# Attention and two feed-forward layers on one core: order of two transfers on the DMA queue, and a PSUM copy in two halves

**Trace summary.** How to read it: one execution, slowest core, us unless ns; L and a number is a source line. 1 busy time by engine, 2 the same in 40 slices (tenths; PEclk the granted TensorE clock), 3 DMA queues, 4 the chain that set the end, 5 groups by cost and what they waited for, 6 DMA issues and landing times.

```text
span 660.6 us, 12196 instructions
## 1 busy us (share of the span) xinstructions
PE 649.4 (98%) x4028; PEld 640.0 (97%) x4028; DVE 400.7 (61%) x537; ACT 397.0 (60%) x740; POOL 401.7 (61%) x354
## 2 busy tenths in 40 slices
PE   8899999999999999999999999999999999999998
PEld 7799999999999999999999999999999999999997
DVE  8777877778778743878688767874433232223222
ACT  6888988888889888657465446764433222222220
POOL 6678796979787784989646455986344422222221
PEclk9999999999999999999999999999999999999999
DMA  6666666676566511322100001222211010001001
GB/s 173 174 173 190 188 169 187 169 214 171 160 171 182 149 52 42 83 64 81 49 0 0 0 16 49 81 64 64 64 65 64 17 48 0 0 0 48 1 1 48
DMA packets 35364, 57.31 MB, mean 87 GB/s; under 512 B 7467, under 2 KB 12662, under 8 KB 35318
## 3 DMA queue, kind: packets, MB, share of 16 engines
q1 hardware_dynamic: 35318, 56.72, 30.6%
HBM read 33.29 MB, written 2.40 MB: 54 GB/s over the span
## 4 chain that ended last, share of the span: by engine, by line
PE 96%; DVE 2%; issue 1%; DMA 0%; ACT 0%; DVEq 0%
PE py L603 10%; PE pH L588 10%; PE pH L587 10%; PE py L602 10%; PE py L601 10%; PE pH L586 10%; PE pm L503 6%; PE po L533 6%; PE ps L518 6%; PE ps L519 6%; PE po L534 6%; PE po L535 6%; DVE part_max L863 1%; DVE part_max L869 1%; DMA q_raw<-qT 0%
## 5 line engine op out<-in xcount | busy, mean ns | idle before, releaser
L1139 POOL TENSOR_TENSOR gl<-fg,gh 128x384 fp32r<-128x384 f32 x96 | 97.3, 1013 | 161.7 <-ACT gh L795 158.2
L970 DVE RECIPROCAL fr<-fd 128x384 f32<-128x384 f32 x48 | 122.5, 2551 | 19.5 <-ACT fd L780 18.8
L869 DVE TENSOR_REDUCE part_max<-pm 128x2 f32<-128x768 f32 x120 | 108.9, 907 | 39.1 <-PE pm L503 37.8
L587 PE MATMUL pH<-xl,win_h 128*128 (+1 forms) x384 | 128.3, 334 | 0.0
L588 PE MATMUL pH<-xh,win_l 128*128 (+1 forms) x384 | 128.3, 334 | 0.0
L586 PE MATMUL pH<-xh,win_h 128*128 (+1 forms) x384 | 128.3, 334 | 0.0
L603 PE MATMUL py<-gh,wout_l 128*128 128x384 f32 x384 | 128.3, 334 | 0.0
L601 PE MATMUL py<-gh,wout_h 128*128 128x384 f32 x384 | 128.3, 334 | 0.0
L602 PE MATMUL py<-gl,wout_h 128*128 128x384 f32 x384 | 128.3, 334 | 0.0
L1072 POOL TENSOR_TENSOR pl<-p,ph 128x576 fp32r<-128x576 f32 x64 | 91.3, 1434 | 39.2 <-ACT p L704 35.0
L698 ACT ACTIVATE ph<-ps 128x576 fp32r<-128x576 f32 x144 | 93.6, 650 | 29.5 <-PE ps L519 27.7
(11 more groups left out here) (86 smaller groups left out, 1248.4 us busy)
## 6 DMA issues: line engine op xcount, KB each, us to landing
kh<-k_hi SPq DMA_DIRECT2D x58, 144.0 KB, 3.2
w_raw<-w_in SPq DMA_DIRECT2D x32, 256.0 KB, 2.8
w_raw<-w_out SPq DMA_DIRECT2D x32, 256.0 KB, 2.6
q_raw<-qT SPq DMA_DIRECT2D x16, 288.0 KB, 3.1
k_pack<-kP SPq DMA_DIRECT2D x16, 288.0 KB, 3.3
v_raw<-v SPq DMA_DIRECT2D x16, 288.0 KB, 3.5
kl<-k_pack SPq DMA_DIRECT2D x32, 144.0 KB, 2.4
q<-q SPq DMA_DIRECT2D x16, 144.0 KB, 2.5
```

Of the source, the lines that this page charges most:

```text
L587: pe.matmul(out, hi, xb, start=False, stop=False)
L970: dve.reciprocal(fr[:, b, :], fd[:, b, :]).then_inc(r_ready, 1)
```

**Old kernel.**

| what | value |
|---|---|
| median of 3 runs | 662.45 us (662.03 to 662.56) |
| the profiled execution | 662.66 us, its span 660.6 us |
| TensorE matmul busy | 649.4 us (98%) |
| VectorE, ScalarE, GpSimd busy | 400.7, 397.0, 401.7 us (about 61% each) |
| the copy of o (L718), 576 columns, x16 | median 653 ns |
| a rounding of 288 columns on ScalarE (L649, at 93.17 us) | 0.45 us |
| the first o matmul (L533), x288 | 288 / 294 / 403 ns (least, median, most) |

**Task.**

```python
def _attn_ref(q, k, v):                      # q, k, v: (2, 8, 1152, 64)
    q_pool = q.reshape(B, H, S // 2, 2, D).mean(axis=3)
    scores = np.matmul(q_pool, k.transpose(0, 1, 3, 2)) / np.sqrt(D)
    scores = scores - np.max(scores, axis=-1, keepdims=True)
    attn = np.exp(scores)
    attn = attn / (np.sum(attn, axis=-1, keepdims=True) + 1e-09)
    return np.matmul(attn, v)

x = attn_out.transpose(0, 2, 1, 3).reshape(B * S // 2, H * D)   # 1152 tokens x 512
# layer 1: w_in 512 x 2048, w_out 2048 x 512
h = x @ w_in;  x = (h * np.tanh(np.log1p(np.exp(h)))) @ w_out
# layer 2: the same sizes, other weights
h = x @ w_in;  x = np.where(h > 0, h, np.exp(h) - 1) @ w_out
```

**Modification.** In the queue's loop, the four moves of `spread_q1(n + 3)` are issued before `spread_inv`, not behind it. The copy of o is two activations, one for each bank of po, each with its own signal; TensorE's first matmul into each bank waits for that bank's copy alone. The counts of other waits on that signal are doubled.

```diff
             def gather_sums(m):
-                sp.wait_ge(o_copied, m + 1)
+                sp.wait_ge(o_copied, 2 * (m + 1))
...
             def move_o(p):
-                sp.wait_ge(o_copied, 2 * (p + 1))
+                sp.wait_ge(o_copied, 4 * (p + 1))
...
                 if n + 3 < HEADS:
                     spread_kh(n + 3)
+                    spread_q1(n + 3)
                 if n % 2 == 0 and n > 0:
                     spread_inv(n // 2 - 1)
-                if n + 3 < HEADS:
-                    spread_q1(n + 3)
...
             def pv(n, kt):
                 if kt == 0:
-                    wait(pe, o_copied, n)
                     wait(pe, vh_done, n + 1)
                     wait(pe, vl_done, n + 1)
...
                 for half in range(2):
                     out, q = po[:, half, 0:HQ], slice(half * HQ, half * HQ + HQ)
+                    if kt == 0 and n > 0:
+                        pe.wait_ge(o_copied, 2 * n - 1 + half)
                     pe.matmul(out, v_one, ph[:, ph_slot(slot, kt), q], start=(kt == 0), stop=False)
...
-                act.activation(halves(o_rows[:, o_slot(n), :]), po[:, :, 0:HQ], ACT.Copy).then_inc(o_copied, 1)
+                for half in range(2):
+                    act.activation(o_rows[:, o_slot(n), half * HQ:half * HQ + HQ], po[:, half, 0:HQ],
+                                   ACT.Copy).then_inc(o_copied, 1)
...
-            dve.wait_ge(o_copied, HEADS)
+            dve.wait_ge(o_copied, 2 * HEADS)
```

**Forecast.** TensorE sets the time while the heads run; 2.0 us from half copies plus 0.5 us from earlier queries make 2.5 us of 662.45, less a little for a second late split: 660.4 us, range 658.7 to 663.0.

**Outcome.** Change in run time: +0.21%.

The changed kernel took 664.07 us (median of 22 executions, 661.64 to 667.06) beside 662.56 us for the kernel before (22 executions, 661.82 to 664.16): a ratio of 1.0021, with a 95% interval of 1.0012 to 1.0031. It is slower by about 1.4 us, and its executions lie further apart.

A forecast was written before the change was run, and what follows sets the result against it.

The forecast's parts named there:

- The half copies of o: TensorE's first o matmul of a head waits for ScalarE's copy of the head before; halves gain 2.0 us of some 2.2.
- a wait of TensorE itself in the last head: The last head's wait of TensorE for the copy of o, counted at 0.5 us within some 2.2 us.
- The queries are no longer waited for: First group of maxima waits for queries in four heads, 2.7 us in all; issued 1.2 us sooner, they are in time.
- I keep 0.5 us of the 2.7: Net gain of 0.5 us from earlier queries, after late rows of inverses delay GpSimd's product, its split and an o matmul.
- a wait of about 0.9 us: TensorE's o matmul, needed at 105.5 us, waits about 0.9 us for GpSimd's split, which ends near 106.4 instead of 103.95.
- a fixed 2.5 us: Rows of inverses go out about 2.5 us later, behind four issues of 0.6 us on the queue.
- room for that in the heads that had waited 0.5 us for the queries: In the heads whose wait for the queries was 0.5 us, the later split was said to have room.
- The way to the other side that was named: GpSimd stays late in six odd heads, 0.5 to 1 us each beyond the gain: about 664.5 us; slower by over 0.2%: 0.11.

**Why the prediction was wrong.**

The forecast was 660.4 us, some 2 us faster; the kernel became about 1.4 us slower.

**The main cause.** The change puts four moves of the queries (`spread_q1`) ahead of the rows of inverses (`spread_inv`), and each issue on that queue takes about 0.6 us. In the four heads 5, 7, 11 and 13, which had waited for the queries before, GpSimd's product with the rows then starts 2.4 to 4.0 us later, over two traces. GpSimd takes its work in program order and stands at that product: its wait for the rows grew from 5.3 us in six odd heads (3.6 us, and the 1.7 us of head 11) to 21.4 us, and to 23.6 us in a usual execution (664.30 us). The split behind the product comes too late for TensorE, which waits 4.9 us for it in four heads, where it had waited 2.7 us for the queries. With the new order alone the kernel is slower by 2.2 us (ratio 1.0049, 1.003 to 1.0069). With the whole change, but the product placed one step later on GpSimd, the loss is gone (0.9985, 0.9975 to 0.9996). That place is worth nothing under the old order: 661.44 us with the half copies, 661.63 without the shift. So the late rows, passed on by GpSimd, are shown to be the cause.

**The half copies of o: right in kind, too large in size.** The prediction counted 2.0 us for them: 0.12 us a head, and 0.5 us for a wait of TensorE itself in the last head. Alone they gave 1.1 us (ratio 0.998, 0.9972 to 0.9989). Of that last wait 0.4 us is still there. A head is shorter by 0.07 us (even) or 0.12 us (odd), not by 0.12 in each; and in the heads that also wait for the queries, TensorE's earlier arrival lengthens that wait as far as the transfers don't come earlier (4.2 us in the trace with the halves alone, 2.9 us in the one with the product later as well, against 2.7 before). The Trainium skill, "Perfetto Trace Analysis", section "Optimizing Scalar/DVE Operations", says that where ScalarE isn't saturated but causes gaps on other engines, breaking up its instructions may let work be done sooner. The trace agrees: two copies of 0.41 us in place of one of 0.65 us, and the weight loads' 3.3 us of waiting for the copy are gone.

**The queries are no longer waited for: right.** The wait of 2.7 us went from every trace with the new order.

**"I keep 0.5 us of the 2.7": the step that failed.** The four heads' waits for the queries had cost 2.7 us; the prediction had the late rows take most of that back and leave a gain of 0.5 us. It had the chain right, from the late rows through the product and the split to an o matmul. For head 5 it forecast a wait of about 0.9 us, and the trace of the quickest execution has 1.15 us. But it shifted the rows by a fixed 2.5 us, taken from the issues of one trace, and found room for that in the heads that had waited 0.5 us for the queries, 7 and 13. To compare the start of the product with before, each execution is lined up at the GpSimd instruction ahead of it. In the execution of 664.30 us the product then starts 2.6, 3.7, 2.9 and 4.0 us later in heads 5, 7, 11 and 13 (head 7: 134.67 less 130.53 us, less the 0.46 us by which that execution was already behind). The two issues of rows took 1.54 and 1.94 us in heads 7 and 13 instead of 1.2 us, and transfers landed up to 4.0 us after their issue. So heads 7 and 13 waited too, 0.97 and 1.22 us (0.40 and 0.19 us even in the quickest execution). Where 0.5 us was to be gained, the new order alone lost 2.2 us.

**One trace, taken as the rule.** Before, a late transfer met free time on GpSimd: its waits for the rows were at most 1.7 us and its split was done 2 to 3 us ahead of need. The change used that time up, so that a later landing reached TensorE: its wait for the split is 2.8 us in one trace of the changed kernel and 4.9 us in the other. The spread grew as well, from 661.82 to 664.16 us before to 661.64 to 667.06 us after. Part of that goes with the clock. Four of the 22 executions, of 664.82 to 667.06 us, show a mean granted clock of 0.997; so do three of 29 of the kernel before that were taken beside the experiments, of 663.98 to 664.24 us. No trace of such an execution of either kernel was kept, so what lowered the clock in them is open. The loss doesn't hang on it: without them the medians are 663.9 and 662.6 us. In the quickest execution the predicted gain is nearly there (a span shorter by 1.0 us); the median is another matter.

**The way to the other side that was named.** The prediction's warning was that GpSimd, once late, would cost 0.5 to 1 us in each of six odd heads beyond the gain, 664.5 us in all. The median was 664.07 us. It came about in four heads, not six: in heads 3 and 9 the split was ready just in time. Their room was used up, though: with the rows issued behind two more loads both of them waited as well (17.28 and 16.41 us a head instead of 14.8).

**What the earlier queries are worth.** With the product one step later, so that the late rows hold nothing up, the whole change took 661.83 us; with the same place of the product, the half copies and the old order it took 661.44 us. So the order brings nothing even then: the waits that take the place of the queries' (the next split and the row of maxima, 2.5 us in the trace) lie right behind it, and GpSimd waits 5.8 us ahead of that split for raw queries that are issued behind the rows. Whether a place for both transfers can be found that keeps the 2.7 us was not tried.

**What to carry to other kernels.**

When a transfer is moved ahead of another on one queue, price the other by who waits for it: an engine that works in program order passes its wait on to everything behind it, here from a product that nobody needed soon to a split that TensorE needed at once. The Trainium skill, "DMA: Bandwidth & Descriptors", section "Rules for kernel authors", advises to issue a DMA early, compute, and wait on its semaphore late; here the wait one step later took back 2.2 us, with the DMA as late as it was. And room that only just holds the median is no room where the landing varies (2.8 to 4.0 us after the issue here): take the latest landing, not the median, and more than one execution before calling a wait absorbed.

**What the runs showed that was not expected.**

The price of a wait of TensorE was not linear. With the rows issued later still, behind two more loads, the kernel took 678.79 us, and single waits grew from at most 1.6 to 3.0 us. At waits of 1.6 us the granted clock had stayed at 1.00. After head 5's 2.9 us it fell from its upper level (2.4 GHz) to the lower (1.2 GHz), when TensorE was already at work again: the mean granted clock was 0.67 from 110.3 to 113 us, and o matmuls that had started 0.13 us apart right behind the wait started 0.24 us apart:

```profile
110.33 0.40 PE L533 MATMUL po<-ph,vt 128*128 128x288 f32 x1 [2.86 <-POOL pl L1074]
110.57 0.29 PE L534 MATMUL po<-pl,vt 128*128 128x288 f32 x1
110.70 0.29 PE L535 MATMUL po<-ph,vt 128*128 128x288 f32 x1
...
113.07 0.44 PE L534 MATMUL po<-pl,vt 128*128 128x288 f32 x1
113.31 0.44 PE L535 MATMUL po<-ph,vt 128*128 128x288 f32 x1
```

Head 5 took 19.25 us, 4.45 us above the 14.8 of an odd head without a wait, though TensorE waited only 2.86 us in it; the rest went with the clock. In the same execution the clock fell behind the waits of 2.77 and 2.96 us in heads 7 and 11 too, and stayed at 1.00 behind those of 2.20 and 1.32 us in heads 3 and 9, which cost little more than themselves (2.4 and 1.6 us). The mean granted clock over a whole execution was 0.987 to 0.992 there.
